# A small expert item with 256-column first-layer matmuls, tokens one item ahead and weight splits four chunks ahead

## The chip, the cores and the metric

The program runs on one core of one Trainium2 chip. The core has five engines with instruction streams of their own: TensorE (PE, matmuls, with its weight loads shown apart as PEld), VectorE (DVE), ScalarE (ACT), GpSimd (POOL) and SyncE (SP), which here only issues DMAs. The engines meet through semaphores alone. The metric is the time of one execution in device microseconds; a lower time is better.

## The reference, cut to what matters

Three parts follow each other. A delta-rule attention over 4 batches, 8 heads and 768 positions gives 3072 tokens of 384 features. A dense layer pair follows (384 to 2048 to 384, with a squared relu between). Then each token goes to one of eight experts, the one with the largest routing logit:

```python
for e in range(E):
    mask = expert_idx == e
    if not mask.any():
        continue
    h = np.maximum(x[mask] @ w1[e], 0.0)          # 384 -> 1024
    out[mask] = gate_w[mask, None] * (h @ w2[e])  # 1024 -> 384
```

The change touches this last part only.

## The kernel before, in words

Matmuls of the dense and the expert part run on fp32r operands, with each fp32 number split into a high part (a copy rounded to fp32r) and a low part (the difference). A product is then three matmuls, high by high, high by low and low by high (`three`, line 1609, whose matmul is line 1611).

**Items.** The tokens lie in 6 tiles of 512 and in 24 blocks of 128. For every tile the program finds its fullest expert and runs one large item for it (`item`, lines 1282, 1512 and 1719): all 512 tokens through that expert, with a gate that is zero for the tokens that belong elsewhere. Every pair of a block and another expert that has tokens in that block becomes a small item (`rest_item`, lines 1296, 1556 and 1748): the block's 128 tokens through that expert. The number of small items is computed on the chip (`n_rest`, at least 1) and read by every engine into a register, which is the count of a hardware loop.

**Chunks.** An expert's weights are used in 8 chunks of 128 hidden features (KE = 8). For a chunk, PE runs the first layer (9 matmuls: 3 parts of the 384 features by 3 products; out to one of four buffers `hid`), then, two chunks later (LAG = 2), the second layer (in a small item 3 matmuls of 384 columns into `out[0]`). Between them ACT writes the relu's high part (`hidden_high`, L1280) and DVE its low part (`hidden_low`, L1508). So PE's order in an item is: first layer of chunks 0, 1, 2, second layer of chunk 0, first layer of chunk 3, second layer of chunk 1, and so on; the second layer of chunks 6 and 7 ends it.

**Splits.** The weights come by DMA into `raw`. ACT writes the high parts of both layers (`split_item_weights`, L1272 and L1275), POOL the low part of the first layer (`split_w1`, L1185), DVE the low part of the second (`split_w2`, L1503). The tokens come into `x_raw`; ACT writes `ex_hi` (L1265) and DVE `ex_lo` (L1498), in `split_item_tokens`. These two tiles hold 512 columns, of which a small item uses the first 128.

**Order.** The order on each engine is written out by hand; an engine that waits holds up everything behind it in its stream. On ACT a small item begins with the token split, then three chunks of weight splits come before the first `hidden_high`. On DVE it begins with the token split, three table loads into registers (L1559 to L1561: the expert, the gate and the block) and the copy of the gates (L1563), which waits for the result of the item before; three weight splits come before the first `hidden_low`. The item ends with an addition to the accumulator `acc` (L1574; in a large item four, L1550). The second layer of an item on PE waits for the additions of the item before, since they read `out`. On SP a small item issues the load of its tokens (L1096), the loads of its weights (L1087, L1091), and the store of the tile before it (L1106), which waits for the additions. After the loop the last block is stored (L1133).

Of the kernel before, what the change touches and what calls it, by code (L numbers as in the profile page):

```python
# [929 lines left out]
def moe_and_experts(nc, xT, w_in, w_out, s_in, b_in, expert_emb, tau_in, w1, w2, x2T, result):  # L930
# [9 lines left out]
    P = 128  # L940
# [3 lines left out]
    KD, KF, KE = DM // P, FF // P, EF // P  # L944
    T = 512
    NT, SUB = TOK // T, T // P
    NB = TOK // P
    EARLY = NT - 1
    REST, HALF = NB * E, NB * E // 2
    RW = E + 1  # L950
    PAD = 32
    RING, LAG = 4, 2
# [5 lines left out]
    with ExitStack() as ctx:  # L958
# [94 lines left out]
        def _(sp):  # L1053
# [67 lines left out]
                sp.wait_ge(e["acc_ready"], SUB * (j + 1))  # L1121
                store(j - 1)
            sp.wait_ge(r["items_ready"], 1)
            n = sp.value_load(n_rest[0:1, 0:1], min_val=1, max_val=REST)
            with sp.Fori(0, n) as k:
                load_rest_x(NT + k, rest_of(rest_block, k + 1, NB - 1))
                load_w(NT + k, rest_of(rest_e, k + 1, E - 1))
                t = rest_of(rest_tile, k, NT - 1)
                sp.wait_ge(e["acc_ready"], SUB * (NT + 1) + k)
                store(t)  # L1130
# [7 lines left out]
        @block.gpsimd  # L1138
        def _(gp):
            nc.gpsimd.memset(ident, 0.0).then_inc(s["made"], 1)  # L1140
            nc.gpsimd.memset(ones[:, :], 1.0).then_inc(s["made"], 1)
            gp.wait_ge(s["made"], 2)
            nc.gpsimd.affine_select(out=ident, in_=ident, compare_op=ALU.not_equal, fill=1.0, base=0,
                                    pattern=[[-1, E]], channel_multiplier=1).then_inc(s["made"], 1)
            nc.gpsimd.iota(e_iota_i[:, :], pattern=[[1, E]], base=0, channel_multiplier=0).then_inc(s["made"], 1)
            nc.gpsimd.iota(n_iota_i[:, :], pattern=[[1, REST]], base=1, channel_multiplier=0).then_inc(s["made"], 1)
            nc.gpsimd.iota(b_iota_i[:, :].rearrange("p (b e) -> p b e", e=E), pattern=[[1, NB], [0, E]], base=0,
                           channel_multiplier=0).then_inc(s["made"], 1)
            nc.gpsimd.iota(x_iota_i[:, :].rearrange("p (b e) -> p b e", e=E), pattern=[[0, NB], [1, E]], base=0,
                           channel_multiplier=0).then_inc(s["made"], 1)  # L1150
            nc.gpsimd.memset(zeros[:, :], 0.0).then_inc(s["made"], 1)
            nc.gpsimd.memset(router_w[:, :, :], 0.0).then_inc(s["made"], 1)
            nc.gpsimd.memset(select[:, :], 0.0).then_inc(s["made"], 1)
            gp.wait_ge(s["made"], 10)
            nc.gpsimd.memset(router_w[:, KD, 0:1], 1.0).then_inc(s["made"], 1)
            for k in range(KD):
                gp.wait_ge(s["made"], 11 + k)
                nc.gpsimd.affine_select(out=select[:, 0:E], in_=select[:, 0:E], compare_op=ALU.not_equal, fill=1.0,
                                        base=-PAD * k, pattern=[[-1, E]], channel_multiplier=1).then_inc(s["made"], 1)
            nc.gpsimd.affine_select(out=select[:, E:RW], in_=select[:, E:RW], compare_op=ALU.not_equal, fill=1.0,  # L1160
                                    base=-PAD * KD, pattern=[[-1, 1]], channel_multiplier=1).then_inc(s["made"], 1)
            gp.sem_inc(s["sq_sum"], 1)
            gp.sem_inc(e["w1_lo_ready"], KE)

            def squares(t):

                for k in range(KD):
                    if k == 2:
                        gp.wait_ge(s["sq_sum"], (KD - 1) * t + 2)
                    gp.wait_ge(s["x2_f_ready"], KD * (t + 1) + k + 1)  # L1170
                    nc.gpsimd.tensor_tensor(sq[:, min(k, 1), :], x2_f[:, k, :], x2_f[:, k, :], ALU.mult).then_inc(s["x2_sq"], 1)  # L1171
                    if k > 0:
                        gp.wait_ge(s["x2_sq"], KD * t + k + 1)
                        nc.gpsimd.tensor_tensor(sq[:, 0, :], sq[:, 0, :], sq[:, 1, :], ALU.add).then_inc(s["sq_sum"], 1)

            gp.wait_ge(s["emb_mm"], 1)
            squares(0)
            with gp.Fori(1, EARLY) as t:
                gp.wait_ge(s["rt_mm"], t)
                squares(t)  # L1180

            def split_w1(j, f):
                c = slice(f * P, (f + 1) * P)
                gp.wait_ge(e["w1_hi_ready"], KE * j + f + 1)
                nc.gpsimd.tensor_tensor(w1_part(1, f), w1_raw[:, :, c], f32(w1_part(0, f)), ALU.subtract  # L1185
                                        ).then_inc(e["w1_lo_ready"], 1)

            for f in range(KE):
                split_w1(0, f)
            gp.wait_ge(s["rt_mm"], EARLY)  # L1190
            squares(EARLY)
            gp.wait_ge(s["down_mm"], KF * NT + RING)
            for t in range(NT):
                nc.gpsimd.memset(acc[:, t * SUB:(t + 1) * SUB, :], 0.0).then_inc(e["zeroed"], 1)
            for j in range(1, NT):
                for f in range(KE):
                    split_w1(j, f)
            gp.wait_ge(r["items_ready"], 1)
            with gp.Fori(0, gp.value_load(n_rest[0:1, 0:1], min_val=1, max_val=REST)) as k:
                for f in range(KE):  # L1200
                    split_w1(NT + k, f)

        @block.scalar
        def _(act):
# [89 lines left out]
                        split_item_weights(j + 1, f)  # L1294

            def rest_item(j):
                split_item_tokens(j, P)
                for f in range(KE + LAG):
                    if f < KE:
                        split_item_weights(j, f)  # L1300
                    if f >= LAG:
                        hidden_high(j, f - LAG, P)

            split_weights(0)
            split_tokens(0)
# [7 lines left out]
                split_item_weights(0, f)  # L1313
            for j in range(NT):
                item(j)
            act.wait_ge(r["items_ready"], 1)
            n = act.value_load(n_rest[0:1, 0:1], min_val=1, max_val=REST)
            with act.Fori(0, n) as k:
                rest_item(NT + k)

# [1 line left out]
        def _(dve):  # L1322
# [189 lines left out]
            def item(j):  # L1512
                for f in range(KE):
# [20 lines left out]
                    if j + 1 < NT and f >= 3:  # L1534
# [2 lines left out]
                dve.wait_ge(e["acc_ready"], SUB * (j + 1))  # L1537
                nc.vector.tensor_copy(gate_now[:, :], coef[:, j * SUB:(j + 1) * SUB, bass.ds(ex, 1)]
                                      .rearrange("p n a -> p (n a)")).then_inc(e["gate_ready"], 1)
                if j + 1 < NT:  # L1540
                    split_item_tokens(j + 1)

                dve.wait_ge(e["down_mm"], KE * (j + 2) + RING)
                dve.wait_ge(e["stored"], 16 * (j + 1))
# [10 lines left out]

            def rest_item(k):
                j = NT + k
                split_item_tokens(j, P)
                ex = dve.value_load(rest_e[0:1, bass.ds(k + 1, 1)], min_val=0, max_val=E - 1)  # L1559
                g = dve.value_load(rest_gate[0:1, bass.ds(k + 1, 1)], min_val=0, max_val=NB)  # L1560
                b = dve.value_load(rest_block[0:1, bass.ds(k + 1, 1)], min_val=0, max_val=NB - 1)  # L1561
                dve.wait_ge(e["acc_ready"], SUB * (NT + 1) + k)
                nc.vector.tensor_copy(gate_now[:, 0:1], coef[:, bass.ds(g, 1), bass.ds(ex, 1)].rearrange("p n a -> p (n a)")  # L1563
                                      ).then_inc(e["gate_ready"], 1)
                for f in range(KE + LAG):
                    if f < KE:
                        split_w2(j, f)
                    if f >= LAG:
                        hidden_low(j, f - LAG, P)
                dve.wait_ge(e["down_mm"], KE * (j + 2) + RING)  # L1570
                dve.wait_ge(e["stored"], 16 * (j + 1))
                dve.wait_ge(e["gate_ready"], j + 1)
                rows = acc[:, bass.ds(b, 1), :].rearrange("p a d -> p (a d)")
                nc.vector.scalar_tensor_tensor(out=rows, in0=out[0][:, 0:DM], scalar=gate_now[:, 0:1],  # L1574
                                               in1=rows, op0=ALU.mult, op1=ALU.add).then_inc(e["acc_ready"], 1)

            split_weights(0)
            split_tokens(0)
# [13 lines left out]
            for j in range(NT):  # L1592
# [2 lines left out]
                if j == EARLY:  # L1595
                    dve.wait_ge(r["first_ready"], 2)
                item(j)
            n = dve.value_load(n_rest[0:1, 0:1], min_val=1, max_val=REST)
            with dve.Fori(0, n) as k:
                rest_item(k)  # L1600

# [1 line left out]
        def _(pe):  # L1603
# [144 lines left out]
            def rest_item(k):  # L1748
                j = NT + k
                pe.wait_ge(e["x_lo_ready"], KD * (j + 2))  # L1750
                for step in range(KE + LAG):
                    f = step
                    if f < KE:
                        pe.wait_ge(e["h_lo_ready"], KE * j + f + 1)
                        pe.wait_ge(e["w1_lo_ready"], KE * (j + 1) + f + 1)
                        for n in range(KD):
                            a_hi, a_lo = (chunk(f)[:, part, n * P:(n + 1) * P] for part in (0, 1))
                            x_hi_part, x_lo_part = ex_hi[:, n, 0:P], ex_lo[:, n, 0:P]
                            i = three(hid[f % RING][:, 0:P], ((a_hi, x_hi_part), (a_hi, x_lo_part), (a_lo, x_hi_part)),
                                      n == 0, n == KD - 1)  # L1760
                        i.then_inc(e["up_mm"], 1)
                    f = step - LAG
# [14 lines left out]
            for j in range(NT):  # L1777
                item(j)
            pe.wait_ge(r["items_ready"], 1)
            n = pe.value_load(n_rest[0:1, 0:1], min_val=1, max_val=REST)  # L1780
            with pe.Fori(0, n) as k:
                rest_item(k)

# [42 lines left out]
```

## Time and profile before

| | |
|---|---|
| median of 3 runs | 1048.07 us (1045.75, 1048.07, 1049.2) |
| profiled execution, its own time | 1046.12 us |
| span from first to last instruction in it | 1043.7 us |
| PE busy | 989.5 us (95%) |
| DVE / ACT / POOL busy | 564.2 / 482.0 / 323.9 us |
| mean granted clock of PE | 0.976 of full speed |

The profile is that of one execution. Busy time counts an engine's own work, not its waiting, branching or issuing of DMAs; these are shown with a q behind the engine's name (DVEq). A time in a row is in microseconds from the first instruction of the program. The granted clock is 1.00 where PE has its full 2.4 GHz and 0.50 where it has 1.2 GHz. The small item fills the last 25 us of the span. Where a view gives busy time by stretch, its columns are the stretch, its length, busy time and instructions (x) of PE, PEld, DVE, ACT and POOL, the granted clock, the DMA engines' share, and GB/s. In a timeline they are start, duration (of all, where several are merged as x3), engine, line, operation, out<-in and shape, and in brackets the engine's idle time before it and what ended it.

### The profile page before, as it was taken

The page shows a single profiled execution, that of the slowest core. Times are in us where ns is not written, and L with a number is a line of the kernel's source. Part 1 is how long each engine was busy: PE and PEld are TensorE (multiplying, and loading weights), DVE is VectorE, ACT ScalarE, POOL GpSimd, SP SyncE. Part 2 cuts the span into 40 slices and gives each one's busy share as a digit, 9 for nine tenths or more (in the row PEclk, how much of TensorE's full clock was granted, in tenths as well). Part 3 has the DMA queues.
Part 4 walks back from the last instruction along what each step waited for, and adds up shares of the span by engine and source line. Part 5 has one row for each costly group of instructions (what it writes and reads, how often), then busy time and mean ns, then how long its engine had stood idle before and what let it go on. Part 6 is the DMA issues. An engine that isn't in the chain of part 4 may idle for free.

```text
span 1043.7 us, 26542 instructions
## 1 busy us (share of the span) xinstructions
PE 989.5 (95%) x10935; PEld 856.9 (82%) x10935; DVE 564.2 (54%) x1077; ACT 482.0 (46%) x988; POOL 323.9 (31%) x292
## 2 busy tenths in 40 slices
PE   4799999999999857999999999999999999999998
PEld 3699999989999846887887878878788798988988
DVE  3677777776776626544343443443446456556524
ACT  2566667666666425433343333433435345433322
POOL 4665565556566410011020020200201822212212
PEclk9899999999999988999999999999999999999995
DMA  7323322333320016110010010100106251355121
GB/s 150 68 61 84 78 62 67 71 84 83 84 69 18 19 49 213 58 54 8 0 61 0 0 60 0 60 0 0 61 1 214 88 177 54 134 181 182 60 101 38
DMA packets 132346, 74.40 MB, mean 71 GB/s; under 512 B 78696, under 2 KB 123760, under 8 KB 132240
## 3 DMA queue, kind: packets, MB, share of 16 engines
q1 hardware_dynamic: 129840, 68.16, 23.4%
q10 hardware_dynamic: 2400, 4.72, 1.2%
q8 instruction: 80, 1.31, 0.5%
q14 instruction: 26, 0.21, 0.1%
HBM read 58.50 MB, written 14.35 MB: 70 GB/s over the span
## 4 chain that ended last, share of the span: by engine, by line
PE 56%; ACT 2%; DVE 2%; DMA 1%; issue 1%; SPq 0%; ACTq 0%; DVEq 0%
PE m_out L1611 29%; PE m_hid L1611 25%; DMA m_raw<-in_moe_w_in_dram 1%; DVE m_act_r L1482 1%; ACT m_x_f L1256 1%; PE m_out L1633 1%; PE m_out L1643 0%; DVE m_g_lo L1485 0%; ACT m_g_hi L1239 0%; DVE m_early_weights L1350 0%; ACT m_act_r L1236 0%; ACT m_early_weights L1213 0%; ACTq L1258 0%; ACT m_early_weights L1275 0%; SPq L1061 0%
## 5 line engine op out<-in xcount | busy, mean ns | idle before, releaser
L1482 DVE SCALAR_TENSOR_TENSOR m_act_r<-m_act_r,m_sb_col 128x512 f32<-128x512 f32 x96 | 81.1, 844 | 136.4 <-ACT m_act_r L1236 136.1
L1185 POOL TENSOR_TENSOR m_early_weights<-m_raw,m_early_weights 128x384 fp32r<-128x384 f32 x56 | 61.1, 1095 | 210.6 <-ACT m_early_weights L1272 210.0
L1171 POOL TENSOR_TENSOR m_sq<-m_x_f 128x512 f32<-128x512 f32 x18 | 20.1, 1132 | 324.5 <-ACT m_x_f L1256 323.7
L1236 ACT ACTIVATE m_act_r<-m_hid 128x512 f32<-128x512 f32 x96 | 57.2, 596 | 133.4 <-PE m_hid L1611 133.4
L1239 ACT ACTIVATE m_g_hi<-m_act_r,m_sb_col 128x512 fp32r<-128x512 f32 x96 | 69.7, 726 | 103.5 <-DVE m_act_r L1482 103.5
L1485 DVE SCALAR_TENSOR_TENSOR m_g_lo<-m_act_r,m_sb_col,m_g_hi 128x512 fp32r<-128x512 f32 x96 | 72.2, 752 | 76.3 <-ACT m_g_hi L1239 76.3
L1611 PE MATMUL m_hid<-m_ex_hi,m_early_weights 128*128 128x512 f32 (+1 forms) x336 | 109.4, 389 | 3.1 <-DVE m_ex_lo L1498 3.1
L1611 PE MATMUL m_hid<-m_x_hi,m_early_weights 128*128 128x512 f32 x288 | 97.2, 399 | 15.5 <-DVE m_x_lo L1356 15.5
L583 DVE TENSOR_TENSOR a_resid_b<-a_vb,a_solve 128x384 bf16<-128x384 f32 x144 | 78.3, 552 | 53.7 <-PE a_solve L810 32.2
L1611 PE MATMUL m_out<-m_early_weights,m_g_hi 128*128 128x384 f32 x400 | 106.9, 349 | 0.0
L1611 PE MATMUL m_out<-m_g_hi,m_early_weights 128*128 128x512 f32 x288 | 97.3, 392 | 1.4 <-DVE m_g_lo L1485 1.4
L1611 PE MATMUL m_hid<-m_x_hi,m_late_weights 128*128 128x512 f32 x288 | 96.6, 389 | 0.0
L1611 PE MATMUL m_out<-m_g_hi,m_late_weights 128*128 128x512 f32 x288 | 94.5, 389 | 0.0
L1280 ACT ACTIVATE m_g_hi<-m_hid 128x512 fp32r<-128x512 f32 (+1 forms) x56 | 30.7, 553 | 135.2 <-PE m_hid L1611 135.2
L1508 DVE SCALAR_TENSOR_TENSOR m_g_lo<-m_hid,m_g_hi 128x512 fp32r<-128x512 f32 (+1 forms) x56 | 35.4, 633 | 87.4 <-ACT m_g_hi L1280 87.2
L1611 PEld LDWEIGHTS m_hid<-m_x_hi,m_early_weights 128*128 128x128 f32 x288 | 54.7, 190 | 31.3 <-issue 19.1
L1611 PEld LDWEIGHTS m_out<-m_early_weights,m_g_hi 128*128 128x128 f32 x400 | 75.3, 196 | 4.0 <-issue 1.2
L1611 PEld LDWEIGHTS m_hid<-m_ex_hi,m_early_weights 128*128 128x128 f32 x336 | 66.5, 204 | 13.8 <-issue 3.4
L385 ACT ACTIVATE a_delta<-a_solve 128x384 bf16<-128x384 f32 x120 | 58.6, 491 | 34.1 <-PE a_solve L787 34.1
L1611 PE MATMUL m_out<-m_early_weights,m_g_lo 128*128 128x384 f32 x200 | 69.5, 347 | 0.0
L810 PE MATMUL a_solve<-a_delta,a_l_hi 128*128 128x48 bf16 x960 | 64.7, 183 | 2.4 <-ACT a_delta L385 0.8
L1611 PEld LDWEIGHTS m_out<-m_g_hi,m_early_weights 128*128 128x128 f32 x288 | 54.1, 188 | 15.4 <-issue 2.7
(222 smaller groups left out, 2384.4 us busy)
## 6 DMA issues: line engine op xcount, KB each, us to landing
m_raw<-in_moe_w_dram SPq DMA_DIRECT2D x56, 384.0 KB, 6.8
a_b_rows<-in_beta_dram SPq DMA_DIRECT2D x48, 128.0 KB, 3.2
a_k_raw<-in_k_dram SPq DMA_DIRECT2D x24, 192.0 KB, 3.2
a_q_raw<-in_q_dram SPq DMA_DIRECT2D x48, 96.0 KB, 2.8
a_v_raw<-in_v_dram SPq DMA_DIRECT2D x24, 192.0 KB, 3.8
xT_scratch<-a_y_T SPq DMA_DIRECT2D x48, 96.0 KB, 2.1
m_x_raw<-xT_scratch SPq DMA_DIRECT2D x6, 768.0 KB, 4.4
x2T_scratch<-m_x_f ACTq DMA_DIRECT2D x6, 768.0 KB, 3.5
```

What stands on the lines that cost most here:

```text
L385: nc.scalar.activation(delta[:, it, gs(HG * hf + i), :], heads(d_bank(i)[:, 0:H * D], D), ACT.Copy).then_inc(sg["d_out"][i], 1)
L583: nc.vector.tensor_tensor(split(resid_b, g), split(vb, g), sum_bank(i)[:, :, :, 0:D] .rearrange("c p r d -> c r p d"), ALU.subtract).then_ ...
L810: last = nc.tensor.matmul(sum_bank(i)[:, h % HP, half(h), 0:D], part[:, g * H + h, :], delta[:, it, g * H + h, :], start=False, stop=True, ...
L1171: nc.gpsimd.tensor_tensor(sq[:, min(k, 1), :], x2_f[:, k, :], x2_f[:, k, :], ALU.mult).then_inc(s["x2_sq"], 1)
L1185: nc.gpsimd.tensor_tensor(w1_part(1, f), w1_raw[:, :, c], f32(w1_part(0, f)), ALU.subtract).then_inc(e["w1_lo_ready"], 1)
L1236: nc.scalar.activation(act_r[:, f % RING, :], hid[f % RING][:, :], ACT.Relu).then_inc(s["relu_ready"], 1)
L1239: nc.scalar.activation(g_hi[:, f % RING, :], act_r[:, f % RING, :], ACT.Identity, bias=sb_col[:, 1:2]).then_inc(s["g_hi_ready"], 1)
L1280: nc.scalar.activation(g_hi[:, f % RING, 0:width], hid[f % RING][:, 0:width], ACT.Relu).then_inc(e["h_hi_ready"], 1)
L1482: nc.vector.scalar_tensor_tensor(out=rr, in0=rr, scalar=sb_col[:, 0:1], in1=rr, op0=ALU.mult, op1=ALU.mult).then_inc(s["sq_ready"], 1)
L1485: nc.vector.scalar_tensor_tensor(out=g_lo[:, f % RING, :], in0=rr, scalar=sb_col[:, 1:2], in1=f32(g_hi[:, f % RING, :]), op0=ALU.add, op1= ...
L1508: nc.vector.scalar_tensor_tensor(out=g_lo[:, f % RING, 0:width], in0=hid[f % RING][:, 0:width], scalar=0.0, in1=f32(g_hi[:, f % RING, 0:wi ...
L1611: i = nc.tensor.matmul(o, a, b, start=first and n == 0, stop=last and n == len(pairs) - 1)
```

## The change

In the small item PE's first layer runs over the first 256 columns of the token tiles instead of 128 (`WIDE`). The upper 128 columns hold tokens of an earlier item, and nothing reads what they give: `hidden_high` and `hidden_low` keep to 128 columns. The load of a small item's tokens moves one item ahead on SP, and so does their split: ACT splits the first small item's tokens right behind the last large item, DVE in the last large item ahead of its additions, and in the loop both split the next item's tokens at the end of an item. The last item of the loop thus loads and splits tokens that no item uses. The weight splits of a small item run four chunks ahead of `hidden_high` and `hidden_low` (`AHEAD`), which means five of them before the first. The bound of the loop's count (`MOST`) goes from 192 to 186.

```diff
+    MOST = REST - NT
+    AHEAD, WIDE = 4, 2 * P
 # SP
+            load_rest_x(NT, rest_of(rest_block, 1, NB - 1))
             with sp.Fori(0, n) as k:
-                load_rest_x(NT + k, rest_of(rest_block, k + 1, NB - 1))
                 load_w(NT + k, rest_of(rest_e, k + 1, E - 1))
+                load_rest_x(NT + k + 1, rest_of(rest_block, k + 2, NB - 1))
 # ACT
             def rest_item(j):
-                split_item_tokens(j, P)
-                for f in range(KE + LAG):
+                for f in range(KE + AHEAD):
                     if f < KE:
                         split_item_weights(j, f)
-                    if f >= LAG:
-                        hidden_high(j, f - LAG, P)
+                    if f >= AHEAD:
+                        hidden_high(j, f - AHEAD, P)
+                split_item_tokens(j + 1, P)
...
             for j in range(NT):
                 item(j)
+            split_item_tokens(NT, P)
             act.wait_ge(r["items_ready"], 1)
 # DVE, in item
-                if j + 1 < NT:
-                    split_item_tokens(j + 1)
+                split_item_tokens(j + 1, T if j + 1 < NT else P)
 # DVE, in rest_item
-                split_item_tokens(j, P)
...
-                for f in range(KE + LAG):
+                for f in range(KE + AHEAD):
                     if f < KE:
                         split_w2(j, f)
-                    if f >= LAG:
-                        hidden_low(j, f - LAG, P)
+                    if f >= AHEAD:
+                        hidden_low(j, f - AHEAD, P)
...
+                split_item_tokens(j + 1, P)
 # PE, in rest_item
-                            x_hi_part, x_lo_part = ex_hi[:, n, 0:P], ex_lo[:, n, 0:P]
-                            i = three(hid[f % RING][:, 0:P], ((a_hi, x_hi_part), (a_hi, x_lo_part), (a_lo, x_hi_part)),
+                            x_hi_part, x_lo_part = ex_hi[:, n, 0:WIDE], ex_lo[:, n, 0:WIDE]
+                            i = three(hid[f % RING][:, 0:WIDE], ((a_hi, x_hi_part), (a_hi, x_lo_part), (a_lo, x_hi_part)),
                                       n == 0, n == KD - 1)
```

## Rows read from the trace of the kernel before

**Rows 1.** Page, DMA issues: out<-in, queue, count, KB each, us to landing.
```profile
m_raw<-in_moe_w_dram SPq DMA_DIRECT2D x56, 384.0 KB, 6.8
```

**Rows 2.** Chain of waits, last 35 us: start, us, what ran.
```profile
1009.42 6.28 PE m_out L1611 x36
...
1018.78 4.17 PE m_hid L1611 x27
...
1037.35 3.00 PE m_out L1611 x9
...
1040.66 0.62 DVE m_acc L1574
```

**Rows 3.** Busy time of each engine and granted clock, by stretch, small item.
```profile
1018.75:1020.80 2.05, 2.02 (x18) 2.03 (x19) 1.57 (x5) 0.77 (x3) 0.00 (x0) 1.00 0.83 304
1020.80:1022.75 1.95, 1.95 (x12) 1.95 (x11) 1.84 (x5) 1.37 (x4) 1.92 (x2) 0.51 0.24 84
1022.75:1040.40 17.65, 17.59 (x70) 17.08 (x70) 5.56 (x10) 4.14 (x12) 3.34 (x4) 0.50 0.00 0
```

**Rows 4.** Timeline of PE, last large item's end and small item.
```profile
1015.35 0.34 PE L1611 MATMUL m_out<-m_early_weights,m_g_lo 128*128 128x384 f32 x1
...
1018.94 0.28 PE L1611 MATMUL m_hid<-m_ex_lo,m_early_weights 128*128 128x128 f32 x1
...
1020.62 0.28 PE L1611 MATMUL m_hid<-m_ex_lo,m_early_weights 128*128 128x128 f32 x1
...
1023.92 0.41 PE L1611 MATMUL m_hid<-m_ex_lo,m_early_weights 128*128 128x128 f32 x1
...
1024.56 0.41 PE L1611 MATMUL m_hid<-m_ex_lo,m_early_weights 128*128 128x128 f32 x1
...
1038.85 0.52 PE L1611 MATMUL m_out<-m_early_weights,m_g_lo 128*128 128x384 f32 x1
...
1039.81 0.52 PE L1611 MATMUL m_out<-m_early_weights,m_g_lo 128*128 128x384 f32 x1
```

**Rows 5.** Timeline of DVE, from the large item's additions on.
```profile
1015.73 2.19 DVE L1550 SCALAR_TENSOR_TENSOR m_acc<-m_out,m_gate_now,m_acc 128x384 f32<-128x384 f32 x4 [4.72 <-PE m_out L1611]
1017.84 0.69 DVE L1498 TENSOR_TENSOR m_ex_lo<-m_x_raw,m_ex_hi 128x128 fp32r<-128x128 f32 x3
...
1019.23 0.15 DVE L1563 COPY m_gate_now<-m_coef 128x1 f32 x1 [0.71 <-issue]
1019.36 1.50 DVE L1503 TENSOR_TENSOR m_early_weights<-m_raw,m_early_weights 128x384 fp32r<-128x384 f32 x3
1020.77 0.28 DVE L1508 SCALAR_TENSOR_TENSOR m_g_lo<-m_hid,m_g_hi 128x128 fp32r<-128x128 f32 x1
1021.17 1.05 DVE L1503 TENSOR_TENSOR m_early_weights<-m_raw,m_early_weights 128x384 fp32r<-128x384 f32 x1
```

**Rows 6.** Timeline of ACT (two rows) and POOL (one), same stretch.
```profile
1010.48 0.71 ACT L1265 ACTIVATE m_ex_hi<-m_x_raw 128x128 fp32r<-128x128 f32 x3 [0.42 <-issue]
...
1020.03 0.28 ACT L1280 ACTIVATE m_g_hi<-m_hid 128x128 fp32r<-128x128 f32 x1 [6.35 <-PE m_hid L1611]
...
1020.80 2.29 POOL L1185 TENSOR_TENSOR m_early_weights<-m_raw,m_early_weights 128x384 fp32r<-128x384 f32 x2 [6.16 <-ACT m_early_weights L1272]
```

**Rows 7.** Line 1780, PE's register load: duration, first and last start.
```profile
L1780 PEldq TENSOR_LOAD <-m_n_rest x1: 488/488/488, 1012.4 to 1012.4; - x1
```

**Rows 8.** Busy time and clock, by stretch, around two earlier pauses of PE.
```profile
812.00:814.60 2.60, 0.08 (x1) 0.00 (x0) 2.60 (x4) 0.97 (x3) 2.60 (x3) 1.00 0.83 274
...
816.00:819.40 3.40, 3.40 (x13) 3.40 (x12) 1.04 (x2) 0.00 (x0) 3.24 (x3) 0.51 0.45 156
819.40:820.00 0.60, 0.60 (x4) 0.51 (x3) 0.00 (x0) 0.00 (x0) 0.60 (x2) 0.96 0.00 0
...
396.40:399.50 3.10, 3.04 (x7) 2.48 (x8) 2.52 (x3) 2.23 (x2) 0.00 (x0) 0.50 1.01 353
399.50:405.00 5.50, 5.50 (x24) 4.21 (x23) 3.68 (x5) 3.61 (x5) 0.00 (x0) 0.99 0.70 220
```

More of the change, by code:

```diff
@@ L1123, in _ @@
             sp.wait_ge(r["items_ready"], 1)
-            n = sp.value_load(n_rest[0:1, 0:1], min_val=1, max_val=REST)
+            n = sp.value_load(n_rest[0:1, 0:1], min_val=1, max_val=MOST)
+            load_rest_x(NT, rest_of(rest_block, 1, NB - 1))
             with sp.Fori(0, n) as k:
-                load_rest_x(NT + k, rest_of(rest_block, k + 1, NB - 1))
                 load_w(NT + k, rest_of(rest_e, k + 1, E - 1))
+                load_rest_x(NT + k + 1, rest_of(rest_block, k + 2, NB - 1))
                 t = rest_of(rest_tile, k, NT - 1)
@@ L1198, in _ @@
             gp.wait_ge(r["items_ready"], 1)
-            with gp.Fori(0, gp.value_load(n_rest[0:1, 0:1], min_val=1, max_val=REST)) as k:
+            with gp.Fori(0, gp.value_load(n_rest[0:1, 0:1], min_val=1, max_val=MOST)) as k:
                 for f in range(KE):
@@ L1315, in _ @@
                 item(j)
+            split_item_tokens(NT, P)
             act.wait_ge(r["items_ready"], 1)
-            n = act.value_load(n_rest[0:1, 0:1], min_val=1, max_val=REST)
+            n = act.value_load(n_rest[0:1, 0:1], min_val=1, max_val=MOST)
             with act.Fori(0, n) as k:
@@ L1597, in _ @@
                 item(j)
-            n = dve.value_load(n_rest[0:1, 0:1], min_val=1, max_val=REST)
+            n = dve.value_load(n_rest[0:1, 0:1], min_val=1, max_val=MOST)
             with dve.Fori(0, n) as k:
@@ L1779, in _ @@
             pe.wait_ge(r["items_ready"], 1)
-            n = pe.value_load(n_rest[0:1, 0:1], min_val=1, max_val=REST)
+            n = pe.value_load(n_rest[0:1, 0:1], min_val=1, max_val=MOST)
             with pe.Fori(0, n) as k:
```

## The prediction

> **What bounds the kernel now.** I read the page first, then the chain of waits, then the busy time by stretch, and last the four engines' timelines in the stretch that the change touches. TensorE (PE) is busy for 95% of the span, so only work or waits of PE count, and the change alters PE's work in one function, the small expert item. How often that function runs decides the size of everything. [rows 1]: 56 weight loads at eight per item are seven items; six are the large items, so exactly one small item runs, and it is the last thing the kernel does. Per-item savings are therefore taken once, and a better hand-over between small items has nothing to act on.
>
> The reader should see three parts in that tail. First, the last large item ends on PE (its last matmul is issued at 1015.35 [rows 4]), and PE then stands still until 1018.78 [rows 2]: DVE first adds four results to the accumulator, then splits the small item's tokens [rows 5], and PE waits for that split. Second, PE works without a break from 1018.78 to 1040.4 [rows 2, 3]. Third, a last addition and the store take the remaining 3.3 us of the 1043.7 us span. In the second part the clock matters more than the waits: the granted clock is 1.00 until 1020.8 and 0.50 (1.2 GHz) from about 1020.9 to the end [rows 3], although PE never idles there. At 128 columns a first-layer matmul comes every 0.112 us at the full level ((1020.62 - 1018.94)/15) and every 0.213 us at half ((1024.56 - 1023.92)/3); a 384-column second-layer matmul takes 0.174 us at full (6.28/36 in [rows 2]) and 0.320 us at half ((1039.81 - 1038.85)/3) [rows 4].
>
> **The change, part by part.** The small item has 8 chunks: 72 first-layer and 24 second-layer matmuls. The first 27 first-layer ones (three chunks) come before the first second-layer one; 45 and 24 follow.
>
> *Tokens one item ahead.* The ACT part of the split (0.71 us) now follows the last large item directly instead of a register load and the loop's entry, the 0.42 us of "issue" in [rows 6]. The DVE part (0.69 us at 1017.84 [rows 5]) moves in front of the four additions, into DVE's 4.7 us of idle time before the additions at 1015.73 [rows 5], so it costs nothing. PE's own loop count was fetched at 1012.4 [rows 7], ahead of its matmuls. So nothing holds PE at the hand-over, and the first matmul goes out at 1015.35 + 0.17 = 1015.5, 3.25 us sooner. On SP one extra token load (192 KB) is queued ahead of the store of the last large tile; it waits for the split (ACT's part ends at 1011.2 [rows 6], DVE's 0.7 us later), long before the additions that release the store, so it delays nothing. A further split of tokens that nobody uses follows at the end on ACT and DVE: three DVE instructions, 0.69 us, beside the 2.4 us between the end of the last addition (1041.28 [rows 2]) and the end of the span. Free unless it became longer than that.
>
> *256 columns.* No row here has 256 columns in this form. Bounds are the 128-column and 384-column rows: 0.112 to 0.174 us at full level, 0.213 to 0.320 at half. 128 columns cost 256 cycles at either level (0.213 us x 1.2 GHz), 384 cost 384 at half, so 128 sits on a floor of 256 cycles, and 256 columns at one per cycle just fill it. I take 0.116 us (two thirds of 0.174) and 0.213 us. Across 72 matmuls that is 0.3 us dearer at equal clock, or 4.5 us at the upper end. So widening saves no time by itself; what it may change is the clock, below.
>
> The Trainium skill (TensorE: Matmul & The Clock Gate, section Back-to-back issue gap) speaks against the edit: it gives one column per cycle plus a small constant, 134 cycles for 128 columns and 262 for 256. By that rule 72 widened matmuls cost 72 x 128 / 2.4 GHz = 3.8 us more at full clock, an estimate from that page, and the gain below would be 2.8 us. The trace disagrees with it at 128 columns, where a matmul takes the 0.112 us that the rule would give to 256 [rows 4], so I go by the rows.
>
> *Weight splits four chunks ahead.* The first second-layer matmul needs DVE's first hidden_low, and this now stands behind five weight splits instead of three. Before, DVE finished it at 1021.05 [rows 5], earlier than PE's 27 matmuls were out (1022.75, where the last stretch of [rows 3] starts), so it cost nothing. That cover goes, because PE now ends them at 1015.5 + 27 x 0.116 = 1018.6. DVE's gate copy, at 1019.23 now, follows three table loads in series; with the token split gone from between it can come 0 to 0.69 us sooner. I take 0.3, because DVE shows 0.71 us idle on issue before that copy [rows 5]: the sequencer limits it. First split at 1019.05. Five splits then take 4 x 0.47 + 0.55 = 2.4 us alone; a split beside a GpSimd (POOL) split takes 1.05 instead of 0.55 [rows 5, 6]. ACT's first relu comes 1.25 us after PE's first matmul (1018.78 to 1020.03 [rows 2, 6]), so it comes at about 1016.8; the later weight chunks then follow it at ACT's pace, and POOL is at chunks 5 to 7 from 1017.5 to about 1020.7, beside two of the five. With 0.28 us for hidden_low, the first second-layer matmul starts at 1021.8 (none beside POOL) to 1023.9 (four); I take 1022.7. PE's wait has moved, not gone: some 4 us between the third first-layer chunk and the first second-layer chunk. All that is queued on PE stands behind it. At this point PE has gained almost nothing (1022.75 before).
>
> *What follows, and the clock.* From there 45 x 0.116 + 24 x 0.174 = 9.4 us at the full level, 45 x 0.213 + 24 x 0.320 = 17.3 us at half; before it took 17.6 [rows 3]. So the clock decides. PE idle for 2.5 us at 812 was followed by a fall at about 816.0, and 384-column matmuls (the first large item's) without a break brought the full level back at about 819.4, after 3.4 us at half [rows 8]; after the long pause before 396.4, 512-column matmuls at half had it back after 3.1 us [rows 8]. In the small item 17.6 us without a break did not bring it back [rows 3]. What PE did differs: there three of four matmuls were 128-column ones, and with the change none is, so I expect a return as at 819: half level for about 3.4 us, which costs 1.7 us (0 without a fall, 7.9 without a return). DVE's later chunks need at most 1.05 + 0.28 us against PE's 9 x 0.116 + 3 x 0.174 = 1.57, so no new wait comes.
>
> **Sum.** PE ends at 1022.7 + 9.4 + 1.7 = 1033.8 against 1040.4, 6.6 us sooner. The profiled execution took 1046.12 us, so it becomes 1039.5. The median of the runs is 1.95 us above that execution; I predict 1048.07 - 6.6 = 1041.5 us.
>
> **Rivals.**
>
> *A: the half level stays to the end.* The wait in the middle makes the clock fall, and the small item's mix doesn't bring it back, as before. For: it did not in 17.6 us. Against: both returns in [rows 8], under matmuls of 384 and 512 columns. PE ends at 1022.7 + 17.3 = 1040.0: gain 0.4, 1047.7 us.
>
> *B: the clock never falls.* For: the wait is the only pause and the work before it is dense. Against: a shorter one was followed by a fall [rows 8]. PE ends at 1032.1: gain 8.3, 1039.8 us; with the earliest first second-layer matmul (1021.8) 1038.9.
>
> *C, slower: 256 columns cost more than the floor.* If they took two cycles each, as 128 do, the pitch at half would be 0.427 us. Such a stream would leave the clock at half as today: 45 x 0.427 + 24 x 0.320 = 26.9, PE ends at 1049.6, 9.2 us later: 1057.3. It decides from 0.222 us at half ((1040.4 - 1022.7 - 7.7)/45); at the 384-column end of the bound (0.320) it is 4.4 us slower. At the full level the turning point is 0.30 us, beyond the bound, so it needs the half level too. For: 128 columns do take two cycles each. Against: 384 take one.
>
> *D: nothing reaches the end.* If another wait held PE to 1018.78, the gain of the clock would stay; it is the forecast with 3 us less waiting in the middle, and gives the same time. So the early tokens are nearly worthless alone.
>
> **Chances.** Forecast (a fall, then a return) 0.68, its own range 1038.5 to 1045 from the half level's length (3 to 5 us), DVE's 1021.8 to 1023.9, and the runs' spread of 3.4 us. B 0.10, A 0.16, C 0.06. Not told from no change is 0.3%, 3.1 us. Faster 0.78, same 0.16, slower 0.06. The range reaches toward A but not to it, and past B: 1037.5 to 1046.
>
> **What would show it.** First small-item matmul within 0.3 us of the last large one; 27 first-layer matmuls, then PE idle for 3 to 5 us with hidden_low (L1508) as releaser; five DVE splits before it, some near 1.05 us; 256-column matmuls at 0.116 or 0.213 us; the granted clock 0.50 for a few us and 1.00 at the end. A clock of 0.50 through the last stretch is A; a pitch above 0.222 us is C. The forecast is wrong if PE's wait in the middle is under 2 us or the first chunk still starts late.

## The result and the profile after

The changed kernel takes 1041.18 us (median of 4 runs, 1040.22 to 1041.69) against 1048.21 us for the kernel before (1045.75 to 1049.2): a ratio of 0.9935 with a 95% interval of 0.9921 to 0.9950, that is 5.2 to 8.3 us less. A second measurement on another occasion (the last experiment below) gave 1041.41 us and 0.9940 (0.9925 to 0.9954). The profiled execution took 1041.14 us with a span of 1038.9 us, against 1046.12 and 1043.7.

The gain is read best inside one profile, from the last matmul of the last large item to the end of PE's work, because what lies ahead of it moves between executions: that last matmul starts at 1015.35 before [rows 4] and at 1016.54 after, and in a second profile of the changed kernel at 1014.13, 2.4 us sooner. From there PE needs 24.98 us before (to 1040.34) and 18.98 us after (to 1035.52): 6.0 us less. From PE's end to the end of the span it is 3.39 us in both, so the extra token split costs nothing. The rest of the 7.0 us between the medians is within their interval, and nothing in the small item accounts for it.

PE's timeline of the small item after the change (start, duration, engine, line, operation, shape; in brackets the idle time before it), to be read against [rows 4]:

```profile
1016.54 0.33 PE L1614 MATMUL m_out<-m_early_weights,m_g_lo 128*128 128x384 f32 x1
1016.72 0.28 PE L1614 MATMUL m_hid<-m_ex_hi,m_early_weights 128*128 128x256 f32 x1
1016.84 0.28 PE L1614 MATMUL m_hid<-m_ex_lo,m_early_weights 128*128 128x256 f32 x1
...
1019.71 0.28 PE L1614 MATMUL m_hid<-m_ex_lo,m_early_weights 128*128 128x256 f32 x1
1019.83 0.28 PE L1614 MATMUL m_hid<-m_ex_hi,m_early_weights 128*128 128x256 f32 x1
1024.25 1.00 PE L1614 MATMUL m_out<-m_early_weights,m_g_hi 128*128 128x384 f32 x2 [4.14 <-DVE m_g_lo L1512]
...
1025.59 0.42 PE L1614 MATMUL m_hid<-m_ex_lo,m_early_weights 128*128 128x256 f32 x1
...
1026.87 0.41 PE L1614 MATMUL m_hid<-m_ex_lo,m_early_weights 128*128 128x256 f32 x1
...
1035.18 0.34 PE L1614 MATMUL m_out<-m_early_weights,m_g_lo 128*128 128x384 f32 x1
```

The first small-item matmul goes out 0.17 us after the last large one: the old wait of 3.1 us is gone. In the kernel before, its row was:

```profile
1018.78 0.32 PE L1611 MATMUL m_hid<-m_ex_hi,m_early_weights 128*128 128x128 f32 x1 [3.09 <-DVE m_ex_lo L1498]
```

After 27 first-layer matmuls PE stands still for 4.14 us, released by `hidden_low` on DVE (L1512 here). The pitch at 256 columns is 0.120 us at the full clock ((1019.71 - 1016.84)/24) and 0.213 us at half ((1026.87 - 1025.59)/6): the same at half as 128 columns had, 7% more at full.

The busy time and the granted clock by stretch, in the columns of [rows 3], for the three first-layer chunks, the wait, the half level, and the rest:

```profile
1016.70:1020.10 3.40, 3.40 (x29) 3.20 (x27) 2.23 (x5) 2.12 (x6) 1.99 (x3) 1.00 0.00 0
1020.10:1024.05 3.95, 0.00 (x1) 0.00 (x0) 3.95 (x8) 1.14 (x4) 1.92 (x2) 1.00 0.55 199
1024.05:1027.40 3.35, 3.15 (x13) 3.16 (x14) 1.87 (x6) 0.00 (x0) 0.00 (x0) 0.52 0.00 0
1027.40:1035.50 8.10, 8.10 (x58) 7.80 (x57) 1.46 (x5) 1.99 (x8) 0.00 (x0) 0.99 0.00 0
```

The clock falls as the wait ends, stays at half for some 3.4 us, and is back at full (0.99 on average) for the last 8.1 us, in which 58 of the matmuls run. Before, it stayed at 0.50 for the last 17.6 us of matmuls [rows 3]. Here is the gain.

DVE's timeline, to be read against [rows 5], and POOL's rows beside it:

```profile
1012.11 1.51 DVE L1502 TENSOR_TENSOR m_ex_lo<-m_x_raw,m_ex_hi 128x128 fp32r<-128x128 f32 x3
1016.92 2.19 DVE L1553 SCALAR_TENSOR_TENSOR m_acc<-m_out,m_gate_now,m_acc 128x384 f32<-128x384 f32 x4 [3.29 <-PE m_out L1614]
1020.06 0.15 DVE L1565 COPY m_gate_now<-m_coef 128x1 f32 x1 [0.95 <-DVE m_acc L1553]
1020.20 3.72 DVE L1507 TENSOR_TENSOR m_early_weights<-m_raw,m_early_weights 128x384 fp32r<-128x384 f32 x5
1023.84 0.28 DVE L1512 SCALAR_TENSOR_TENSOR m_g_lo<-m_hid,m_g_hi 128x128 fp32r<-128x128 f32 x1
...
1035.85 0.62 DVE L1576 SCALAR_TENSOR_TENSOR m_acc<-m_out,m_gate_now,m_acc 128x384 f32 x1 [1.26 <-PE m_out L1614]
1036.38 0.69 DVE L1502 TENSOR_TENSOR m_ex_lo<-m_x_raw,m_ex_hi 128x128 fp32r<-128x128 f32 x3
```
```profile
1012.42 5.00 POOL L1188 TENSOR_TENSOR m_early_weights<-m_raw,m_early_weights 128x384 fp32r<-128x384 f32 x5 [27.23 <-ACT m_early_weights L1275]
1018.75 3.35 POOL L1188 TENSOR_TENSOR m_early_weights<-m_raw,m_early_weights 128x384 fp32r<-128x384 f32 x3 [1.34 <-ACT m_early_weights L1275]
```

Five weight splits (3.72 us) stand in front of `hidden_low`, and POOL works beside the first two. One by one (line L1507 in that stretch, shortest, median and longest in ns) they spread like this:

```profile
L1507 DVE TENSOR_TENSOR m_early_weights<-m_raw,m_early_weights x5: 544/546/1342, 1020.2 to 1023.4; 128x384 fp32r<-128x384 f32 x5
```

The first took 1.05 us and the second 1.34, the other three 0.55 each. The last row of DVE's timeline is the split of tokens that no item uses; it ends at 1037.07, 1.8 us before the span does.

### The profile page after: what moved, and what is told of

The parts are those of the page before. It is cut to its first block, busy times and chain, and to the rows that moved or that the text cites. A ratio compares the mean times of both kernels' runs of the same rounds, so it can differ in the third digit from the quotient of the medians.

```text
span 1038.9 us, 26555 instructions
## 1 busy us (share of the span) xinstructions
PE 984.9 (95%) x10935; PEld 852.4 (82%) x10935; DVE 563.9 (54%) x1080; ACT 482.0 (46%) x991; POOL 323.7 (31%) x292
## 4 chain that ended last, share of the span: by engine, by line
PE 57%; ACT 2%; DVE 2%; issue 1%; DMA 1%; ACTq 0%; SPq 0%; DVEq 0%
PE m_out L1614 29%; PE m_hid L1614 26%; ACT m_x_f L1259 1%; DVE m_act_r L1486 1%; PE m_out L1636 1%; DMA m_raw<-in_moe_w_in_dram 1%; PE m_out L1646 0%; DVE m_early_weights L1507 0%; DVE m_g_lo L1489 0%; ACT m_g_hi L1242 0%; ACT m_act_r L1239 0%; ACT m_early_weights L1278 0%; ACTq L1261 0%; DVE m_early_weights L1354 0%; ACT m_early_weights L1216 0%
## 5 line engine op out<-in xcount | busy, mean ns | idle before, releaser
L1614 PE MATMUL m_out<-m_early_weights,m_g_hi 128*128 128x384 f32 x400 | 103.9, 341 | 4.1 <-DVE m_g_lo L1512 4.1
L1614 PE MATMUL m_hid<-m_ex_hi,m_early_weights 128*128 128x512 f32 (+1 forms) x336 | 105.6, 378 | 0.0
L1512 DVE SCALAR_TENSOR_TENSOR m_g_lo<-m_hid,m_g_hi 128x512 fp32r<-128x512 f32 (+1 forms) x56 | 35.4, 633 | 85.7 <-ACT m_g_hi L1283 85.5
L1614 PEld LDWEIGHTS m_hid<-m_ex_hi,m_early_weights 128*128 128x128 f32 x336 | 62.6, 190 | 10.4
```

Of the source, the lines that this page charges most:

```text
L1512: nc.vector.scalar_tensor_tensor(out=g_lo[:, f % RING, 0:width], in0=hid[f % RING][:, 0:width], scalar=0.0, in1=f32(g_hi[:, f % RING, 0:wi ...
L1614: i = nc.tensor.matmul(o, a, b, start=first and n == 0, stop=last and n == len(pairs) - 1)
```

## The experiments

My theory: the small item's time is set by the clock; 256 columns matter because the clock comes back under them, while the early tokens and the four-chunk lead only move PE's wait. The rivals: the gain is the removed hand-over wait, or the longer lead, or the clock would have come back anyway. The times below are medians, each with its ratio to the kernel before; "PE's stretch" is the one of 24.98 us before and 18.98 after, worked out as above.

**256 columns alone** (on the kernel before):

```diff
+    WIDE = 2 * P
...
-                            x_hi_part, x_lo_part = ex_hi[:, n, 0:P], ex_lo[:, n, 0:P]
-                            i = three(hid[f % RING][:, 0:P], ...
+                            x_hi_part, x_lo_part = ex_hi[:, n, 0:WIDE], ex_lo[:, n, 0:WIDE]
+                            i = three(hid[f % RING][:, 0:WIDE], ...
```

> The kernel before with 256 columns alone; tokens and weight splits as before. My theory (the gain is the clock's return under 256-column matmuls): PE still starts 3.1 us late, but has its second layer ready when the 27 first-layer matmuls are out, so no second wait; the clock stays at 1.00 or falls for about 3.4 us and returns; PE's small item takes 72 x 0.119 + 24 x 0.174 = 12.8 us plus 0 to 1.7, against 21.6 before: 7 to 9 us faster than before, 1039.5 to 1041, that is as good as the whole change. Rival (the gain is the earlier start and the removed hand-over wait): at most 2 us faster than before, clock 0.50 to the end.

Measured: 1039.79 us, ratio 0.9915 (0.9891 to 0.9939). The stretches are the old hand-over wait, 0.5 us at full, the half level, and the rest:

```profile
1017.40:1020.50 3.10, 0.01 (x2) 0.01 (x1) 2.79 (x7) 0.00 (x0) 0.00 (x0) 1.00 0.00 0
1020.50:1021.00 0.50, 0.50 (x4) 0.50 (x5) 0.05 (x1) 0.00 (x0) 0.00 (x0) 1.00 0.32 117
1021.00:1024.45 3.45, 3.45 (x18) 3.45 (x18) 2.81 (x6) 1.26 (x4) 1.00 (x1) 0.51 0.58 211
1024.45:1035.00 10.55, 10.55 (x78) 10.24 (x76) 6.06 (x12) 5.08 (x15) 4.12 (x4) 1.00 0.01 2
```

The wait of the kernel before is still there, the clock falls behind it as before, and under 256 columns it comes back. That one edit gives the whole gain. PE's stretch is 17.95 us, 1.0 us shorter than with the whole change; the medians can't tell the two apart. It lies between these rows:

```profile
1017.07 0.34 PE L1612 MATMUL m_out<-m_early_weights,m_g_lo 128*128 128x384 f32 x1
...
1034.68 0.34 PE L1612 MATMUL m_out<-m_early_weights,m_g_lo 128*128 128x384 f32 x1
```

**Early tokens alone** (the changed kernel with the other two undone):

```diff
-    AHEAD, WIDE = 4, 2 * P
+    AHEAD, WIDE = 2, P
```

> The changed kernel with 128 columns and two chunks ahead, so only the tokens come one item ahead. Theory: the first small-item matmul follows the last large one at once, PE then idles some 2.5 us before the first second-layer matmul, the clock falls and stays at 0.50: 45 x 0.213 + 24 x 0.320 = 17.3 us after that wait; 1 to 2 us faster than before, 1046 to 1047. Rival (the earlier start is worth its 3.2 us): 3 us faster or more.

Measured: 1046.59 us, ratio 0.9981 (0.9967 to 0.9995), some 2 us less than before. PE's stretch is 24.21 us, 0.8 us shorter. First-layer chunks, wait, and the rest at half:

```profile
1016.50:1019.70 3.20, 3.19 (x29) 3.05 (x27) 2.19 (x4) 1.98 (x6) 1.21 (x2) 1.00 0.00 0
1019.70:1022.95 3.25, 0.00 (x0) 0.00 (x0) 3.04 (x6) 1.13 (x4) 2.04 (x2) 0.61 0.67 242
1022.95:1040.60 17.65, 17.63 (x69) 17.14 (x69) 5.23 (x12) 3.63 (x12) 2.00 (x2) 0.50 0.00 0
```

A wait of 3.25 us stands in the middle in place of the 3.1 us at the start, longer than the 2.5 us I expected, and the 69 matmuls behind it take 17.6 us at half level, as in [rows 3].

**Early tokens and four chunks ahead, 128 columns:**

```diff
-    AHEAD, WIDE = 4, 2 * P
+    AHEAD, WIDE = 4, P
```

> The changed kernel with 128 columns again: tokens early and weight splits four ahead. Theory: PE waits about 4 us in the middle, clock falls and does not return: within 1 us of the kernel before, 1047 to 1048.5, all of the change's 7 us gone. Rival (256 columns do nothing for the clock, which would have come back anyway): about 1041, as the changed kernel.

Measured: 1047.63 us, ratio 0.9992 (0.9979 to 1.0005): no gain. PE's stretch is 25.15 us, 0.2 us longer than before. The same three stretches:

```profile
1017.10:1020.30 3.20, 3.17 (x29) 3.03 (x27) 2.19 (x4) 2.00 (x6) 1.98 (x3) 1.00 0.00 0
1020.30:1024.45 4.15, 0.00 (x0) 0.00 (x0) 3.96 (x8) 1.11 (x4) 2.02 (x2) 0.74 0.52 190
1024.45:1042.10 17.65, 17.62 (x69) 17.14 (x69) 3.16 (x10) 1.99 (x8) 0.00 (x0) 0.50 0.00 0
```

This kernel differs from the changed one by the columns alone. It has the same wait, 4.2 us, and the clock does not come back. It fell within the wait here (0.74 on average over it) and as the wait ended in the changed kernel, but that doesn't decide: in the kernel before it fell 2 us behind the wait and did not come back either [rows 3]. So the return is the widening's. Why the columns decide it, these runs do not show.

**Two chunks ahead, the rest of the change kept:**

```diff
-    AHEAD, WIDE = 4, 2 * P
+    AHEAD, WIDE = 2, 2 * P
```

> The changed kernel with the weight splits two chunks ahead again (three DVE splits before the first hidden_low instead of five). Theory: PE's wait in the middle shortens from 4.1 to about 2.7 us, so 1 to 1.5 us faster than the changed kernel, 1039.5 to 1040.2, and up to 1.7 us more where the clock does not fall. Rival (four ahead pays later in the item): slower than the changed kernel, with new waits on DVE or ACT in the second half of the small item.

Measured: 1039.79 us, ratio 0.9912 (0.9887 to 0.9937). Wait, first matmuls, half level and rest:

```profile
1020.10:1023.30 3.20, 0.00 (x1) 0.00 (x0) 3.20 (x6) 1.14 (x4) 1.92 (x2) 1.00 0.68 246
1023.30:1023.90 0.60, 0.59 (x3) 0.59 (x4) 0.60 (x3) 0.00 (x0) 0.00 (x0) 1.00 0.00 0
1023.90:1027.35 3.45, 3.45 (x17) 3.45 (x16) 1.53 (x5) 1.10 (x3) 0.52 (x1) 0.51 0.00 0
1027.35:1034.60 7.25, 7.25 (x53) 6.96 (x51) 3.03 (x6) 2.54 (x9) 1.50 (x2) 1.00 0.00 0
```

The wait is 3.2 instead of 4.1 us and PE's stretch 18.09 us, 0.9 us shorter, just under the 1 to 1.5 us I expected; the medians alone don't separate the two. No new wait comes later. The longer lead costs time in this item and gives none back. This kernel and the one with the early tokens alone also differ by the columns only: 18.09 us with 256, 24.21 with 128. And with 256 columns alone PE's stretch was 17.95 us, so the early tokens add nothing to the widening.

**`hidden_low` first.** The wait in the middle is DVE's queue, so DVE's small item was reordered; each split is followed at once by its chunk's `hidden_low`, and the table loads with the gate copy come later. The rest is the changed kernel (arguments cut at `...`):

```diff
             def rest_item(k):
                 j = NT + k
-                ex = dve.value_load(...)
-                g = dve.value_load(...)
-                b = dve.value_load(...)
-                dve.wait_ge(e["acc_ready"], SUB * (NT + 1) + k)
-                nc.vector.tensor_copy(gate_now[:, 0:1], ...).then_inc(e["gate_ready"], 1)
-                for f in range(KE + AHEAD):
-                    if f < KE:
-                        split_w2(j, f)
-                    if f >= AHEAD:
-                        hidden_low(j, f - AHEAD, P)
+                for f in range(KE):
+                    split_w2(j, f)
+                    hidden_low(j, f, P)
+                    if f == 2:
+                        ex = dve.value_load(...)
+                    if f == 3:
+                        g = dve.value_load(...)
+                    if f == 4:
+                        b = dve.value_load(...)
+                    if f == 5:
+                        dve.wait_ge(e["acc_ready"], SUB * (NT + 1) + k)
+                        nc.vector.tensor_copy(gate_now[:, 0:1], ...).then_inc(e["gate_ready"], 1)
```

> The changed kernel with DVE's small item reordered: each weight split directly followed by that chunk's hidden_low, and the three table loads with the gate copy spread over chunks 2 to 5. Theory (the wait in the middle is DVE's queue, and the clock falls because of it): hidden_low of chunk 0 stands behind one split, PE's wait shrinks from 4.1 us to 0.5 to 1, the clock stays at 1.00 through the small item: 3.3 + 1.7 = 5 us faster than the changed kernel, 1036. Rival (the clock falls whatever precedes it, or the table loads now hold up later chunks): 3 us or less, 1038 or more.

Measured: 1035.14 us, ratio 0.9873 (0.9856 to 0.9890); the changed kernel beside it on the same chip 1041.41. First-layer chunks, wait and rest, then DVE's first split and `hidden_low`, and the two ends of PE's stretch:

```profile
1015.90:1019.35 3.45, 3.44 (x29) 3.23 (x27) 3.20 (x6) 2.13 (x6) 2.06 (x3) 1.00 0.00 0
1019.35:1019.75 0.40, 0.01 (x1) 0.01 (x1) 0.40 (x3) 0.40 (x3) 0.40 (x1) 1.00 0.55 204
1019.75:1029.50 9.75, 9.75 (x69) 9.48 (x69) 6.43 (x15) 2.72 (x10) 1.82 (x2) 1.00 0.21 74
```
```profile
1018.26 1.15 DVE L1507 TENSOR_TENSOR m_early_weights<-m_raw,m_early_weights 128x384 fp32r<-128x384 f32 x1
1019.34 0.28 DVE L1512 SCALAR_TENSOR_TENSOR m_g_lo<-m_hid,m_g_hi 128x128 fp32r<-128x128 f32 x1
```
```profile
1015.78 0.33 PE L1616 MATMUL m_out<-m_early_weights,m_g_lo 128*128 128x384 f32 x1
...
1029.21 0.34 PE L1616 MATMUL m_out<-m_early_weights,m_g_lo 128*128 128x384 f32 x1
```

The wait is 0.4 us, the clock never falls, and PE's stretch is 13.77 us, 5.2 us shorter than with the change. This version beats both kernels.

**The same with 128 columns** (`WIDE = P` in it), to tell what made the clock fall:

> The same reordered kernel with 128 columns. It tells what made the clock fall in the kernel before. If the pause did (theory), the clock stays at 1.00 although the matmuls have 128 columns, and the time is within 1 us of the 256-column version, 1036. If a stream of 128-column matmuls makes it fall by itself (rival), the granted clock is 0.50 through most of the small item and the time is 1044 or more.

Measured: 1036.26 us, ratio 0.9885 (0.9870 to 0.9900). The stretches, the first-layer matmuls by shape (busy us, mean ns of one), and the two ends of PE's stretch:

```profile
1018.05:1021.20 3.15, 3.15 (x29) 3.03 (x27) 2.90 (x5) 1.95 (x6) 1.92 (x3) 1.00 0.00 0
1021.20:1021.80 0.60, 0.04 (x2) 0.03 (x1) 0.60 (x3) 0.60 (x3) 0.60 (x1) 1.00 0.21 77
1021.80:1031.25 9.45, 9.45 (x69) 9.15 (x69) 6.40 (x15) 2.55 (x10) 1.79 (x2) 1.00 0.23 80
```
```profile
L1616 PE MATMUL m_hid<-m_ex_hi,m_early_weights 128*128 128x128 f32 x48 | 8.7, 268 | 0.0
L1616 PE MATMUL m_hid<-m_ex_lo,m_early_weights 128*128 128x128 f32 x24 | 6.6, 275 | 0.0
```
```profile
1017.92 0.33 PE L1616 MATMUL m_out<-m_early_weights,m_g_lo 128*128 128x384 f32 x1
...
1030.93 0.34 PE L1616 MATMUL m_out<-m_early_weights,m_g_lo 128*128 128x384 f32 x1
```

The clock stays at 1.00 through 96 matmuls, 72 of them of 128 columns, and PE's stretch is 13.34 us, the shortest of all. It differs from the narrow kernel above by DVE's order alone. So the pause is what made the clock fall, and without a long pause the widening buys nothing within PE's stretch and costs 0.4 us of it. The median is 1.1 us higher than with 256 columns, where I expected 1 at most; the two intervals overlap, and in the two profiles the difference lies ahead of the small item (its first matmul at 1018.1 against 1015.95), not in it. One profile of each can't show where the medians' difference comes from.

**The changed kernel again**, beside these two:

> The changed kernel unaltered, on the same chip as the two reordered ones, so that they can be set against it: 1041.2, with one pause of about 4 us and some 3.4 us at 0.50.

Measured: 1041.41 us, PE's stretch 19.02 us, with a wait of 4.1 us: as the first time.

## Why the prediction was right

*Time.* 1041.5 was forecast and 1041.18 came, with the forecast's own case: a moved wait, a fall, a return. That the two times agree to 0.3 us is partly luck. PE's stretch gained 6.0 us where the sum has 6.6, because the second layer started 0.4 us later than forecast and then took 0.2 us more; 1.0 us of the 7.0 between the medians lies outside that stretch. The profiled execution took 1041.14 us, not 1039.5, mostly because the last large item ended 1.2 us later in it.

*One small item.* Confirmed: 72 first-layer matmuls of 256 columns.

*Hand-over.* 3.25 us of earlier start were forecast; the first matmul comes 0.17 us behind the last large one. That this is worth little by itself was argued under rival D and is shown by the early tokens alone: 0.8 us of PE's stretch. The kernel with 256 columns alone is rival D's own case, PE held at the hand-over and the clock's gain kept; D gave it the forecast's time; it took 1.0 us less of PE's stretch than the changed kernel, as it waits 3.1 us where that one waits 4.1.

*256 columns.* 0.116 and 0.213 us forecast, 0.120 and 0.213 measured. The floor of 256 cycles that the forecast read off for 128 columns holds at half level; at full, 0.112 us are 269 cycles and 0.120 us 288. The half-level pitch is below the 0.222 us from which rival C decides. The Trainium skill's rule (TensorE: Matmul & The Clock Gate, section Back-to-back issue gap), by which the widening would have cost 3.8 us, is given there for a matmul by itself; for a stream that loads weights for each matmul, the same section says, it counts too little at few columns. The trace agrees: 128 columns take 0.112 us where the rule has 134 cycles, 0.056 us, while 256 columns take 0.120 where it has 262 cycles, 0.109 us. With both versions free of a fall the widening cost 0.4 us of PE's stretch.

*The wait in the middle.* The second layer was to start 7.35 us after the last large matmul (1015.35 to 1022.7); it started after 7.71. The gate copy came 3.14 us after the additions began (3.2 forecast). The five splits took 3.72 us where 3.4 were forecast (2.4 alone and twice 0.5 beside POOL), two of them beside POOL as said; the second took 1.34 instead of 1.05. The DVE token split took 1.51 us instead of 0.69, also beside POOL, in idle time where it cost nothing.

*The clock.* Half level for 3.4 us and then full again was forecast from [rows 8], and 3.4 us came; from the second layer's start PE needed 11.3 us, 11.1 forecast. The comparison behind it ("What PE did differs") is shown by the narrow kernel, where only the columns differ. Rival A is what that kernel does; the 0.4 us of gain computed for it lies within its interval. Rival B came only in the versions without the long wait.

*What the forecast left out.* It took the wait in the middle as given. That the wait could be removed by DVE's order alone, and that the widening then wins nothing in PE's stretch, it did not see.

## What to carry to other kernels

Read the granted clock of each stretch beside the busy time: a stretch with PE busy throughout can still run at half speed behind a pause, and whether it recovers can depend on the shape of the matmuls in it. Before padding matmuls to win the clock back, look for the pause that lost it; here reordering one engine's queue was worth 5.2 us of PE's stretch more, and left nothing in that stretch for the padding to win. When work is moved earlier to start an engine sooner, follow that engine to its next wait: here all but 0.8 us of a 3.3 us earlier start was given back 27 matmuls later. All of this was seen in one small item per execution.

## What the runs showed of the hardware

The same 69 matmuls of 128 and 384 columns took 9.5 us at the full level where a pause of 0.6 us preceded them, and 17.6 us at half, without a return, where a pause of 3.1, 3.3 or 4.2 us stood ahead of them or of the first chunks. With 256 columns the level was back 3.4 us after each fall, in three kernels. At half level a 128-column fp32r matmul takes as long as one of 256 columns (0.213 us for both), at full 0.112 against 0.120 us. A DVE weight split takes 0.55 us alone and 1.04 to 1.34 us while POOL does one of its own.
